# Channel mix: the current token's share of the blends moves from GpSimd to ScalarE in halves 1 and 2

## The chip, the cores and the metric

One NeuronCore of one Trainium2 chip runs the whole program. The metric is the device time of one execution in microseconds (us), here the median of three runs.

## What is computed

The program chains three layers: attention within hash buckets, a mixture of four attention experts, and a channel mix. The change touches only the last one, on x of 2 sequences by 768 tokens by 512 channels, with 1024 hidden channels:

```python
x_prev = np.concatenate([np.zeros((B, 1, D), dtype=np.float32), x[:, :-1, :]], axis=1)
xk = mu_k * x + (1.0 - mu_k) * x_prev
xr = mu_r * x + (1.0 - mu_r) * x_prev
k = np.maximum(xk @ w_k, 0.0)
v = k * k @ w_v
r = 1.0 / (1.0 + np.exp(-(xr @ w_r)))
return (r * v).astype(np.float32)
```

A "blend" below is one of xk and xr for one block of 128 channels; the "current token's share" of it is `mu * x`, the rest is `(1 - mu) * x_prev`.

## The kernel before, in words

The channel mix works on four halves of a sequence, p = 0 to 3, of 384 tokens each; channels lie on the 128 partitions, tokens along the free dimension. p = -1 stands for the work ahead of the first half. Every engine runs its own program (`step(p, i)`), in the order in which it is written, and the engines meet by semaphores. A half has three stages on TensorE:

- **k**: for each of 8 blocks f of 128 hidden channels, 12 matmuls (4 channel blocks by 3 products) into one of four banks. All products are made of a rounded high part and a remainder (`_h`, `_l`: hi by hi, lo by hi, hi by lo).
- **r**: for each of 3 blocks t of 128 tokens, 12 matmuls into one of two banks (`turned`). The third of a half waits in line 1426 for `sig_exp`: ScalarE must have emptied the bank of the first with its Exp (line 1471).
- **v**: for each of the 3 token blocks, 24 matmuls, on the squares.

Beside the k stage, the other engines take each f in the same order (the *f loop*). ScalarE: `relu` out of the bank (line 1461), the rounding of the square to `sq_h` (1464), the rounding of a blend to `m_h` (1455). VectorE: `sq` (relu times relu, 1521), `both` (the blend's second part added to the first, 1506), `sq_l` (remainder of the square, 1527), `m_l` (remainder of the blend, 1513). GpSimd: `now`, the current token's share (1364). The blends that are made in one half feed the products of the next: 8 in half 1 and 8 in half 2, one at each f (`extras`). Half 3 makes none. In half 0 there are 12, 4 of them beside its f loop and 8 beside its v stage (`r_extras`), and p = -1 makes 4, with `now` on ScalarE already (line 1479). `now` and `both` have two buffers each, so `now` waits for the `both` of two blends earlier. After its 8 rounds of the f loop ScalarE makes the Exp of the three r blocks, and VectorE the reciprocals and the last product (1534, 1536, 1541).

The functions that matter are `step` and `take_now` of GpSimd, `step` of ScalarE and `add_before` of VectorE.

Of the kernel before, what the change touches and what calls it, by code (L numbers as in the profile page):

```python
# [17 lines left out]
ACT = mybir.ActivationFunctionType  # L18
# [43 lines left out]
def lsh_moe_channel_mix(nc, qT, kT, v, proj, w_qk, w_vg, wo, mu_k, mu_r, w_k, w_v, w_r, out):  # L62
# [21 lines left out]
    with ExitStack() as whole:  # L84
        def sbw(name, shape, dt):
            return whole.enter_context(nc.sbuf_tensor(name, shape, dt))

        def sem(name):
            return whole.enter_context(nc.semaphore(name))
# [19 lines left out]
        mu = sbw("mu", [P, 2, DC], F32)  # L109
# [5 lines left out]
        LOT_POOL = LOT_V  # L115
# [23 lines left out]
        with ExitStack() as st:  # L139
            def sb(name, shape, dt):  # L140
                return st.enter_context(nc.sbuf_tensor(name, shape, dt))
# [1068 lines left out]
        with ExitStack() as st:  # L1210
# [14 lines left out]
            now = [sb(f"now{n}", [P, HALF], F32) for n in range(2)]  # L1225
# [12 lines left out]
            split_hi = sem("split_hi")  # L1238
            now_first = sem("now_first")
            now_ready = sem("now_ready")  # L1240
            both_ready = sem("both_ready")
            mix_hi = sem("mix_hi")
            mix_lo = sem("mix_lo")
# [13 lines left out]
            def lot_parts(n):  # L1257

                if n < LOT_R:
                    w = slice(n * P, (n + 1) * P)  # L1260
                    return wk_h[:, :, w], wk_l[:, :, w]
                if n < LOT_V:
                    return wr_h[:, n - LOT_R, :], wr_l[:, n - LOT_R, :]
                return wv_h[:, n - LOT_V, :], wv_l[:, n - LOT_V, :]

            def lot_raw(n):
                r = mlp_raw[n % RING][:, :]
                return r.rearrange("p (c n) -> p c n", n=P) if n < LOT_R else r
# [8 lines left out]
            def mix_list(p):  # L1277

                own = [(1, 0, c) for c in range(DC)] if p == -1 else [(0, 1, c) for c in range(DC)] if p == 0 else []
                ahead = [(1, a, c) for a in range(2) for c in range(DC)] if 0 <= p < G - 1 else []  # L1280
                return own + ahead
# [6 lines left out]
            def extras(p, f):  # L1288

                if p == 0:  # L1290
                    got = [("mix", (0, 1, MIX_R_AT.index(f)))] if f in MIX_R_AT else []
                    return got + [("lot", n) for n in range(LOT_PACE[f], LOT_PACE[f + 1])]
                return [("mix", mix_list(p)[f])] if p < G - 1 else []

            def r_extras(p, t):

                if p == 0:
                    got = [("lot", n) for n in range(LOT_PACE[FC + t], LOT_PACE[FC + t + 1])] if t < OT else []
                    ahead = [m for m in mix_list(0) if m[0] == 1]
                    return got + [("mix", m) for m in ahead[3 * (t - 2):3 * (t - 1)] if t >= 2]  # L1300
                return []

            def per_half(pick, by=1):
                return Count({p: pick(p) for p in H_STEPS}, by=by, passes=H_LOOPS)

            d_mix = per_half(mix_list)
            d_now = per_half(lambda p: mix_list(p) if p >= 0 else [])
            d_k = per_half(lambda p: list(range(FC)) if p >= 0 else [])
            d_t = per_half(lambda p: list(range(OT)) if p >= 0 else [])

# [8 lines left out]
            def tokens(p, m, i, before=0):  # L1319

                d, a, c = m
                seq, half = divmod(p + d, 2)
                at = half * HALF + 1 - before
                return xT[:, bass.ds(i * DC + (seq * DC + c), 1), at:at + HALF].rearrange("p a s -> p (a s)")

            def mix_before(p, m, back):

                n = d_mix.place[p, m] - back
                return d_mix.order[n] if n >= 0 else None
# [23 lines left out]
            @block.gpsimd  # L1353
            def _(pool):
                for t in range(OT):
                    pool.memset(res[:, t, :], 0.0).then_inc(res_free[t], 16)

                def take_now(p, m, i):

                    k = d_mix.place[p, m]  # L1360

                    b = mix_before(p, m, 2)
                    pool.wait_ge(both_ready, d_mix(*b, i))
                    pool.tensor_tensor(now[k % 2][:, :], tokens(p, m, i),  # L1364
                                       mu[:, m[1], m[2]:m[2] + 1].broadcast_to([P, HALF]), ALU.mult).then_inc(now_ready, 1)

                def split_lot(n):
                    hi_, lo_ = lot_parts(n)
                    pool.wait_ge(split_hi, n + 1)
                    pool.tensor_tensor(lo_, lot_raw(n), hi_.bitcast(F32), ALU.subtract).then_inc(split_lo_pool, 1)  # L1370

                def step(p, i):
                    for f in range(FC):
                        for kind, what in extras(p, f):
                            if kind == "mix":
                                take_now(p, what, i)
                            elif what >= LOT_POOL:
                                split_lot(what)
                    for t in range(2 * OT):
                        for kind, what in r_extras(p, t):  # L1380
                            if kind == "mix":
                                take_now(p, what, i)
                            elif what >= LOT_POOL:
                                split_lot(what)

                run_halves(pool, step)
# [59 lines left out]
            @block.scalar  # L1446
            def _(act):
                def split_lot(n):
                    act.wait_ge(mlp_loaded[n % RING], 16 * (n // RING + 1))
                    act.copy(lot_parts(n)[0], lot_raw(n)).then_inc(split_hi, 1)  # L1450

                def mix(p, m, i):
                    k = d_mix.place[p, m]
                    act.wait_ge(both_ready, d_mix(p, m, i))
                    act.copy(m_h[(p + m[0]) % 2][:, m[1], m[2], :], both[k % 2][:, :]).then_inc(mix_hi, 1)  # L1455

                def step(p, i):
                    for f in range(FC):
                        act.wait_ge(k_filled, d_k(p, f, i))

                        act.activation(relu[f % 2][:, :], k_bank[f % 4][:, 0:HALF], ACT.Relu).then_inc(relu_done, 1)  # L1461
                        act.wait_ge(sq_done, d_k(p, f, i))

                        act.copy(sq_h[:, f, :], sq[f % 2][:, :]).then_inc(sq_hi, 1)  # L1464
                        for kind, what in extras(p, f):
                            split_lot(what) if kind == "lot" else mix(p, what, i)
                    for t in range(2 * OT):
                        if t < OT:
                            act.wait_ge(r_filled, d_t(p, t, i))
                            act.wait_ge(res_free[t], i * 32 + 16 * (1 + p))  # L1470
                            act.activation(res[:, t, :], r_bank[(p * OT + t) % 2][:, 0:DM], ACT.Exp, scale=-1.0).then_inc(sig_exp, 1)
                        for kind, what in r_extras(p, t):
                            split_lot(what) if kind == "lot" else mix(p, what, i)

                act.wait_ge(mu_loaded, 32)
                for k, m in enumerate(mix_list(-1)):
                    if k >= 2:
                        act.wait_ge(both_ready, k - 1)
                    act.activation(now[k % 2][:, :], tokens(-1, m, 0), ACT.Copy,
                                   scale=mu[:, m[1], m[2]:m[2] + 1]).then_inc(now_first, 1)  # L1480
                    if k == 0:
                        split_lot(0)
                    if k >= 1:
                        mix(-1, mix_list(-1)[k - 1], 0)
                mix(-1, mix_list(-1)[-1], 0)
                split_lot(1)
                run_halves(act, step)

            @block.vector
            def _(dve):  # L1490
# [6 lines left out]
                def add_before(p, m, i):  # L1497

                    k = d_mix.place[p, m]
                    if k >= 2:  # L1500
                        dve.wait_ge(mix_lo, d_mix(*mix_before(p, m, 2), i))
                    if p == -1:
                        dve.wait_ge(now_first, k + 1)
                    else:
                        dve.wait_ge(now_ready, d_now(p, m, i))
                    dve.scalar_tensor_tensor(out=both[k % 2][:, :], in0=tokens(p, m, i, 1), scalar=one_mu[:, m[1], m[2]:m[2] + 1],  # L1506
                                             in1=now[k % 2][:, :], op0=ALU.mult, op1=ALU.add).then_inc(both_ready, 1)

# [95 lines left out]
```

## Time and profile before

| | before |
|---|---|
| median of 3 runs | 604.67 us (604.61 to 606.41) |
| the profiled execution's own time | 604.62 us |
| its span, first to last instruction | 602.8 us |
| mean granted TensorE clock | 0.982 |
| channel mix within the span | about 409.6 to 602.8 us |
| half 1 on TensorE, from its first k product | 467.31 to 514.20 us |
| half 2 | 514.20 to 557.27 us |
| GpSimd busy, whole span | 88.2 us, 29.8 of it in 28 `now` |

Engines are named in rows as PE (TensorE), DVE (VectorE), ACT (ScalarE) and POOL (GpSimd). A row of a timeline gives the start, the duration, the engine, the line, the operation, what it writes and reads, and in brackets how long the engine stood idle before it and what released it. Matmuls overlap, so their starts are compared, not their durations. An instruction on another engine also starts a little before the one ahead of it has ended.

### The profile page before, as it was taken

How to read it: one execution, taken by the hardware profiler on the slowest of the kernel's cores; microseconds unless marked ns; L12 is line 12 of the kernel's file. 1: busy time of each engine (PE TensorE's matmuls, PEld its weight loads, DVE VectorE, ACT ScalarE, POOL GpSimd, SP SyncE). 2: the span in 40 equal slices, each digit the busy share in tenths (PEclk: the TensorE clock that was granted, in tenths of full speed). 3: DMA queues.
4: the chain of work that ended last, by engine and by line, in shares of the span. 5: the costliest groups of instructions: out<-in, count | busy, mean ns of one | idle time of the engine just before them, and what ended most of it. 6: DMA issues, size and time to landing. Idle time of an engine off the chain costs nothing. (4 is left out here: it accounts for less than half of the span.)

```text
span 602.8 us, 9693 instructions
## 1 busy us (share of the span) xinstructions
PE 549.0 (91%) x3280; PEld 434.4 (72%) x3280; DVE 392.6 (65%) x776; ACT 325.7 (54%) x700; POOL 88.2 (15%) x92
## 2 busy tenths in 40 slices
PE   1769999999999999888989999986888989999997
PEld 0657777767776767487877878665766968978986
DVE  1587777777777786234444455647977995794472
ACT  2558788877888778334575645615652440440420
POOL 2060000000000020300141001012165430310000
PEclk9979999999999999989999999997999989999999
DMA  4573454454545451043222222001340000000001
GB/s 116 151 217 90 95 153 117 122 129 103 143 112 154 111 139 49 0 107 70 53 54 53 54 54 52 1 1 38 104 138 19 35 1 35 18 2 35 18 0 52
DMA packets 25618, 45.17 MB, mean 75 GB/s; under 512 B 4080, under 2 KB 11760, under 8 KB 25456
## 3 DMA queue, kind: packets, MB, share of 16 engines
q1 hardware_dynamic: 25584, 44.73, 28.2%
q8 instruction: 20, 0.33, 0.2%
q14 instruction: 14, 0.11, 0.1%
HBM read 17.97 MB, written 4.72 MB: 38 GB/s over the span
## 5 line engine op out<-in xcount | busy, mean ns | idle before, releaser
L628 DVE TENSOR_REDUCE smin<-score 128x1 f32<-128x768 f32 x96 | 91.9, 957 | 45.8 <-PE score L487 41.6
L562 ACT ACTIVATE prob<-score,sbias,ssc 128x768 f32<-128x768 f32 x96 | 95.4, 993 | 24.5 <-DVE sbias L631 21.5
L486 PE MATMUL score<-khh,qhl 128*128 128x384 f32 x192 | 76.1, 397 | 13.0 <-DMA qhl<-lo 8.1
L576 ACT COPY probT<-turned 128x384 f32<-128x384 f32 x144 | 63.9, 478 | 36.2 <-PE turned L499 36.2
L499 PE MATMUL turned<-ident,prob 128*128 128x128 f32 x576 | 80.9, 277 | 2.8 <-DVE probT L646 2.1
L499 PEld LDWEIGHTS turned<-ident,prob 128*128 128x128 f32 x576 | 70.1, 143 | 8.1 <-DVE probT L646 2.8
L519 PE MATMUL mixed<-probT,v_nat 128*64 128x384 f32 x360 | 67.8, 499 | 0.0
L487 PE MATMUL score<-klm,qm 128*128 128x384 f32 x192 | 66.8, 348 | 0.0
L486 PEld LDWEIGHTS score<-khh,qhl 128*128 128x128 f32 x192 | 37.5, 195 | 40.2 <-issue 33.3
L1395 PE MATMUL score<-m_h,wk_h 128*128 128x384 f32 x128 | 45.1, 353 | 8.0 <-DVE m_l L1513 4.2
L1395 PE MATMUL score<-m_l,wk_h 128*128 128x384 f32 x128 | 44.0, 343 | 0.0
L1395 PE MATMUL score<-m_h,wk_l 128*128 128x384 f32 x128 | 43.9, 343 | 0.0
L1186 DVE TENSOR_REDUCE e_smin<-score 128x1 f32<-128x128 f32 (+5 forms) x48 | 29.7, 620 | 20.7 <-PE score L982 20.6
L413 POOL TENSOR_TENSOR rinv_w<-ones,rinv 128x384 f32<-128x384 f32 x16 | 13.3, 829 | 187.9 <-DVE rinv L613 187.9
L1536 DVE RECIPROCAL res<-res 128x512 f32<-128x512 f32 x12 | 40.2, 3353 | 0.4
L1364 POOL TENSOR_TENSOR now<-xT,mu 128x384 f32<-128x384 f32 x28 | 29.8, 1065 | 65.1 <-DVE both L1506 65.1
L519 PEld LDWEIGHTS mixed<-probT,v_nat 128*64 128x64 f32 x360 | 21.9, 136 | 23.8 <-issue 23.8
L1461 ACT ACTIVATE relu<-score 128x384 f32<-128x384 f32 x32 | 15.6, 487 | 43.1 <-PE score L1395 43.1
L487 PEld LDWEIGHTS score<-klm,qm 128*128 128x128 f32 x192 | 37.9, 197 | 0.0
L1104 ACT ACTIVATE e_prob<-score,e_smin 128x128 f32<-128x128 f32 (+5 forms) x48 | 30.6, 637 | 10.3 <-DVE e_smin L1186 9.2
L1464 ACT CAST sq_h<-sq 128x384 fp32r<-128x384 f32 x32 | 16.4, 514 | 30.8 <-DVE sq L1521 30.8
L1395 PEld LDWEIGHTS score<-m_h,wk_h 128*128 128x128 f32 x128 | 24.6, 192 | 11.1 <-DVE wk_l L1495 5.4
(153 smaller groups left out, 1168.6 us busy)
## 6 DMA issues: line engine op xcount, KB each, us to landing
khh<-qhl SPq DMA_DIRECT2D x32, 192.0 KB, 3.2
qk<-in_qT_dram SPq DMA_DIRECT2D x16, 192.0 KB, 3.4
qk<-in_kT_dram SPq DMA_DIRECT2D x16, 192.0 KB, 3.4
qm<-qhl SPq DMA_DIRECT2D x16, 192.0 KB, 3.5
klm<-lo SPq DMA_DIRECT2D x16, 192.0 KB, 4.0
qhl<-lo SPq DMA_DIRECT2D x16, 192.0 KB
v_nat<-in_v_dram SPq DMA_DIRECT2D x8, 384.0 KB, 3.2
out_dram<-res SPq DMA_DIRECT2D x12, 256.0 KB, 2.0
```

The lines of the kernel that those rows point to most:

```text
L486: pe.matmul(o, qhl[h][:, w], khh[h][:, cols(n)], start=True, stop=False)
L487: ins = pe.matmul(o, qm[h][:, w], klm[h][:, cols(n)], start=False, stop=True)
L499: ins = pe.transpose(turned[half][:, j * P:(j + 1) * P], prob[s % 2][:, half, j * P:(j + 1) * P], ident[:, :])
L519: ins = pe.matmul(mix_bank(p, half)[hh * D:(hh + 1) * D, 0:HALF], v_nat[pp][:, hh, j, :], probT[pp][hh][:, j, cols(half)], start=(j == 0), ...
L562: act.activation(prob[s % 2][:, :, :], score[s % 2][:, :, 0:HALF], ACT.Exp, bias=sbias[:, s % 2, :], scale=ssc[:, s % 2, :], accum_out=ssu ...
L576: act.copy(*turned_copy(p, s, half)).then_inc(probT_act, 1)
L628: dve.tensor_reduce(smin[:, b, :], score[b][:, :, 0:HALF], AX.XY, ALU.min).then_inc(min_ready, 1)
L1104: act.activation(e_prob[s % 2][:, 0:n], flat(s % 2)[:, 0:n], ACT.Exp, bias=e_smin[:, s % 2, :], scale=-1.0, accum_out=e_ssum[g % 2][:, h, ...
L1186: dve.tensor_reduce(e_smin[:, s % 2, :], flat(s % 2)[:, 0:n], AX.X, ALU.min).then_inc(e_min, 1)
L1364: pool.tensor_tensor(now[k % 2][:, :], tokens(p, m, i), mu[:, m[1], m[2]:m[2] + 1].broadcast_to([P, HALF]), ALU.mult).then_inc(now_ready, 1)
L1395: ins = pe.matmul(o, a, b, start=(first and n == 3 * len(pairs) - 1), stop=(last and n == 0))
L1536: dve.reciprocal(res[:, t, :], res[:, t, :]).then_inc(sig_done, 1)
```

## The change

In halves 1 and 2, `now` is made by ScalarE: a new `take_now` in its program, called between `relu` and `sq_h` of each f, as an ACTIVATE with function Copy and `mu` as scale per partition, counted by a semaphore of its own. GpSimd keeps the 12 `now` of half 0 and skips the 16 others. VectorE's `both` waits for the new semaphore from half 1 on.

```diff
-            d_now = per_half(lambda p: mix_list(p) if p >= 0 else [])
+            d_now = per_half(lambda p: mix_list(p) if p == 0 else [])
+            d_now_act = per_half(lambda p: mix_list(p) if p >= 1 else [])
...
 # GpSimd, step(p, i), at both places
-                            if kind == "mix":
+                            if kind == "mix" and p == 0:
                                 take_now(p, what, i)
-                            elif what >= LOT_POOL:
+                            elif kind == "lot" and what >= LOT_POOL:
                                 split_lot(what)
...
 # ScalarE
+                def take_now(p, m, i):
+
+                    k = d_mix.place[p, m]
+                    act.wait_ge(both_ready, d_mix(*mix_before(p, m, 2), i))
+                    act.activation(now[k % 2][:, :], tokens(p, m, i), ACT.Copy,
+                                   scale=mu[:, m[1], m[2]:m[2] + 1]).then_inc(now_act_ready, 1)
+
                 def step(p, i):
                     for f in range(FC):
                         act.wait_ge(k_filled, d_k(p, f, i))
 
                         act.activation(relu[f % 2][:, :], k_bank[f % 4][:, 0:HALF], ACT.Relu).then_inc(relu_done, 1)
+                        for kind, what in extras(p, f):
+                            if kind == "mix" and p >= 1:
+                                take_now(p, what, i)
                         act.wait_ge(sq_done, d_k(p, f, i))
...
 # VectorE, add_before
                     if p == -1:
                         dve.wait_ge(now_first, k + 1)
+                    elif p == 0:
+                        dve.wait_ge(now_ready, d_now(p, m, i))
                     else:
-                        dve.wait_ge(now_ready, d_now(p, m, i))
+                        dve.wait_ge(now_act_ready, d_now_act(p, m, i))
```

ScalarE, before, the head of half 1 behind the branch that opens the loop over halves 1 and 2:

```order
L1314 UNCONDITIONAL_BRANCH
L1461 ACTIVATE relu<-score 128x384
L1464 CAST sq_h<-sq 128x384
L1455 CAST m_h<-both 128x384
L1461 ACTIVATE relu<-score 128x384
L1464 CAST sq_h<-sq 128x384
```

and the same place after the change:

```order
L1316 UNCONDITIONAL_BRANCH
L1470 ACTIVATE relu<-score 128x384
L1463 ACTIVATE now<-xT,mu 128x384
L1476 CAST sq_h<-sq 128x384
L1457 CAST m_h<-both 128x384
L1470 ACTIVATE relu<-score 128x384
L1463 ACTIVATE now<-xT,mu 128x384
```

Each f has four ScalarE instructions in place of three, the new one behind `relu` and ahead of `sq_h`.

GpSimd, before, the whole of its channel mix:

```order
L1356 MEMSET res 128x512 x3
L1364 TENSOR_TENSOR now<-xT,mu 128x384 x4
L1370 TENSOR_TENSOR wv_l<-mlp_raw,wv_h 128x512 x8
L1364 TENSOR_TENSOR now<-xT,mu 128x384 x8
L1314 UNCONDITIONAL_BRANCH
L1364 TENSOR_TENSOR now<-xT,mu 128x384 x16
```

and after the change:

```order
L1358 MEMSET res 128x512 x3
L1366 TENSOR_TENSOR now<-xT,mu 128x384 x4
L1372 TENSOR_TENSOR wv_l<-mlp_raw,wv_h 128x512 x8
L1366 TENSOR_TENSOR now<-xT,mu 128x384 x8
L1316 UNCONDITIONAL_BRANCH
L1316 REGISTER_ALU
```

The 16 of halves 1 and 2 are gone; nothing else of GpSimd moves.

## Rows read from the trace of the kernel before

**Rows 1.** The page's first part: busy time of each engine, whole span.

```profile
PE 549.0 (91%) x3280; PEld 434.4 (72%) x3280; DVE 392.6 (65%) x776; ACT 325.7 (54%) x700; POOL 88.2 (15%) x92
```

**Rows 2.** Windows of halves 1 and 2: length; busy (instructions) by engine; clock; DMA.

```profile
467.31:514.20 46.89, 43.89 (x205) 38.31 (x204) 36.96 (x46) 13.94 (x29) 11.36 (x10) 0.96 0.06 23
514.20:557.27 43.07, 42.09 (x206) 36.88 (x205) 33.11 (x41) 13.05 (x27) 7.30 (x6) 1.00 0.05 19
```

**Rows 3.** Waits of TensorE, 461 to 557 us: total, times, longest.

```profile
PE turned L1395 <- ACT res L1471: 4.0, 2, 3.0
```

**Rows 4.** TensorE's timeline, around the third r product of half 1.

```profile
484.28 0.39 PE L1395 MATMUL turned<-wr_h,m_h 128*128 128x512 f32 x1
...
489.63 0.40 PE L1395 MATMUL turned<-wr_l,m_h 128*128 128x512 f32 x1
493.03 0.79 PE L1395 MATMUL turned<-wr_h,m_h 128*128 128x512 f32 x1 [3.00 <-ACT res L1471]
...
497.40 0.40 PE L1395 MATMUL mixed<-wv_h,sq_h 128*128 128x512 f32 x1
```

**Rows 5.** TensorE's timeline, around the third r product of half 2.

```profile
530.84 0.39 PE L1395 MATMUL turned<-wr_h,m_h 128*128 128x512 f32 x1
...
536.20 0.40 PE L1395 MATMUL turned<-wr_l,m_h 128*128 128x512 f32 x1
537.57 0.50 PE L1395 MATMUL turned<-wr_h,m_h 128*128 128x512 f32 x1 [0.98 <-ACT res L1471]
...
540.47 0.40 PE L1395 MATMUL side<-wv_h,sq_h 128*128 128x512 f32 x1
```

**Rows 6.** VectorE's timeline, half 1: first and last `sq`, first last product.

```profile
471.92 0.54 DVE L1521 TENSOR_TENSOR sq<-relu 128x384 f32<-128x384 f32 x1
...
490.86 0.55 DVE L1521 TENSOR_TENSOR sq<-relu 128x384 f32<-128x384 f32 x1
...
504.62 0.63 DVE L1541 TENSOR_TENSOR res<-mixed,res 128x512 f32<-128x512 f32 x1
```

**Rows 7.** VectorE's timeline, half 2: first `sq`, then f = 5 to 7.

```profile
517.00 0.56 DVE L1521 TENSOR_TENSOR sq<-relu 128x384 f32<-128x384 f32 x1 [1.91 <-ACT relu L1461]
...
530.55 0.55 DVE L1521 TENSOR_TENSOR sq<-relu 128x384 f32<-128x384 f32 x1
...
532.21 1.13 DVE L1513 TENSOR_TENSOR m_l<-both,m_h 128x384 fp32r<-128x384 f32 x1
533.26 0.55 DVE L1521 TENSOR_TENSOR sq<-relu 128x384 f32<-128x384 f32 x1
533.73 0.61 DVE L1506 SCALAR_TENSOR_TENSOR both<-xT,one_mu,now 128x384 f32<-128x384 f32 x1
534.39 0.56 DVE L1527 TENSOR_TENSOR sq_l<-sq,sq_h 128x384 fp32r<-128x384 f32 x1
534.92 0.56 DVE L1513 TENSOR_TENSOR m_l<-both,m_h 128x384 fp32r<-128x384 f32 x1
535.39 0.55 DVE L1521 TENSOR_TENSOR sq<-relu 128x384 f32<-128x384 f32 x1
```

**Rows 8.** GpSimd's timeline, half 2: the last `now` of the program.

```profile
531.71 1.22 POOL L1364 TENSOR_TENSOR now<-xT,mu 128x384 f32<-128x384 f32 x1 [1.49 <-DVE both L1506]
```

**Rows 9.** ScalarE's timeline, half 2: `m_h` of f = 6 and the next `relu`.

```profile
534.37 0.52 ACT L1455 CAST m_h<-both 128x384 fp32r<-128x384 f32 x1
534.79 0.49 ACT L1461 ACTIVATE relu<-score 128x384 f32<-128x384 f32 x1
```

**Rows 10.** Instructions of three lines, duration in ns min/median/max (L1513 from 471 us).

```profile
L1479 ACT ACTIVATE now<-xT,mu x4: 610/611/614, 409.6 to 412.6; 128x384 f32<-128x384 f32 x4
L1364 POOL TENSOR_TENSOR now<-xT,mu x28: 815/1212/1219, 413.3 to 531.7; 128x384 f32<-128x384 f32 x28
L1513 DVE TENSOR_TENSOR m_l<-both,m_h x16: 559/1128/1133, 470.7 to 534.9; 128x384 fp32r<-128x384 f32 x16
```

**Rows 11.** Groups of ScalarE's instructions, whole span: the load of its function table.

```profile
L582 ACT ACT_TABLE_LOAD x1 | 1.3, 1283 | 0.7 <-PEq L1590 0.7
```

More of the change, by code:

```diff
@@ L1240, in lsh_moe_channel_mix @@
             now_ready = sem("now_ready")
+            now_act_ready = sem("now_act_ready")
             both_ready = sem("both_ready")
@@ L1380, in step @@
                         for kind, what in r_extras(p, t):
-                            if kind == "mix":
+                            if kind == "mix" and p == 0:
                                 take_now(p, what, i)
-                            elif what >= LOT_POOL:
+                            elif kind == "lot" and what >= LOT_POOL:
                                 split_lot(what)
@@ L1472, in step @@
                         for kind, what in r_extras(p, t):
+                            if kind == "mix" and p >= 1:
+                                take_now(p, what, i)
                             split_lot(what) if kind == "lot" else mix(p, what, i)
```

## The prediction

> **What bounds the kernel now.** The busy shares come first: TensorE is at 91% and GpSimd at 15% [rows 1]. That alone says that taking work from GpSimd saves nothing of its own; what counts is whom its work delays. Cutting the channel mix into halves shows where TensorE is not fed: half 1 takes 46.89 us with 43.89 of it busy and a clock of 0.96, half 2 takes 43.07 [rows 2], although both have the same matmuls. TensorE's waits in these halves name one releaser of weight: twice, 4.0 us in all, the r product waited for ScalarE's Exp, once 3.0 us and once about 1 [rows 3]. That is the third r product, which needs the bank of the first.
>
> TensorE's timeline prices both places. In half 1 the second r product starts its last matmul at 489.63. The 23 steps from 484.28 take 0.233 us each, so the third could start at 489.86. It starts at 493.03, and its 12 matmuls take until 497.40, 4.37 us in place of 12 x 0.233 = 2.79 [rows 4]: after the gap the granted clock is at the lower of its two levels, 1.2 in place of 2.4 GHz, for a while, which the clock of 0.96 in the window reflects [rows 2]. In half 2 it could start at 536.43 and starts at 537.57, and takes 2.90 us: a gap of 1.1 us costs hardly any clock [rows 5].
>
> Why is the Exp late? It stands behind the eight rounds of the f loop, and there VectorE sets the pace. In half 1 its `sq` starts at 471.92 for f = 0 and at 490.86 for f = 7, which is 2.71 us a round [rows 6], while TensorE needs (530.84 - 514.20) / 8 = 2.08 for its k block (the first of these is where half 2 starts in its window) [rows 2, 5]. In half 2 two rounds stand side by side. From 530.55 to 533.26 a round takes 2.71, with an `m_l` of 1.13; from 533.26 to 535.39 it takes 2.13, with an `m_l` of 0.56, and nothing else in it differs [rows 7]. In the first of them GpSimd's `now` runs from 531.71 to 532.93, over the start of `m_l`; it is GpSimd's last, and in the round behind it GpSimd is idle [rows 8]. Of 16 `m_l` the median takes 1128 ns and the least 559 [rows 10]. So `now` on GpSimd holds up an `m_l` of VectorE, and 0.58 us a round is its price.
>
> **The change part by part.**
>
> *Removed: 16 `now` on GpSimd.* Median 1.21 us each [rows 10]. Nothing of that duration is on the path; its side effect is. Without it `m_l` takes 0.56 and VectorE's round 2.13 us. The 12 `now` of half 0 stay, so nothing ahead of 467.31 moves by this. GpSimd has no other work in halves 1 and 2 that could take the place, and no DMA is issued or passed.
>
> *Added: 16 `now` on ScalarE.* The price is a row of this kernel: the same instruction, made for p = -1, takes 0.61 us [rows 10]. ScalarE has room for it: it is busy 13.94 us of 46.89 in half 1 [rows 2], and 16 x 0.61 = 9.8 us over both halves is added. But it stands ahead of `sq_h`, so the question is whether ScalarE and VectorE together form a slower round. The loop of dependences is `relu`, `now`, `both`, `m_h`, next `relu`. `m_h` to `relu` is 0.42 from start to start, 0.10 less than `m_h` lasts [rows 9]; by the same overlap `relu` to `now` is 0.49 - 0.09 = 0.40. `now` takes 0.61 and `both` 0.61 [rows 7, 10], with 0.03 for each handoff to another engine (`both` ends at 534.34, `m_h` starts at 534.37) [rows 7, 9]. Sum: 0.40 + 0.61 + 0.03 + 0.61 + 0.03 + 0.42 = 2.10. VectorE's own 2.13 is still the longer. I take 2.13. What waits behind `now` on ScalarE is `sq_h`: `now` ends 0.52 after `relu` has, and `sq`, which `sq_h` needs, takes 0.55 [rows 7], so `sq_h` loses nothing. The wait inside `now` is for a `both` two blends back, long past.
>
> *The new wait of `both`.* It replaces one with another; VectorE has none more.
>
> *Sum, half 1.* `sq` of f = 7 starts at 471.92 + 7 x 2.13 = 486.83. From that `sq` to the third r product was 493.03 - 490.86 = 2.17 [rows 4, 6], so the Exp is done at 489.00, and TensorE arrives at 489.86: the gap closes with 0.86 us to spare. Gain 493.03 - 489.86 = 3.17 for the gap and 4.37 - 2.79 = 1.58 for the clock, together 4.75.
>
> *Half 2.* It starts 4.75 earlier. First `sq` at 517.00 - 4.75 = 512.25, the eighth 14.91 later at 527.16, Exp done 535.39 to 537.57 = 2.18 behind that [rows 5, 7], at 529.34; TensorE arrives at 536.43 - 4.75 = 531.68. The gap closes with 2.34 to spare. Gain 1.14 + 0.11 = 1.25.
>
> *What is late next?* The third v product of each half waits for VectorE's first product L1541, which in half 1 starts 13.76 after the eighth `sq` [rows 6]: at 486.83 + 13.76 = 500.59. TensorE wants that bank two v products of 24 x 0.233 behind the third r product, at 489.86 + 2.79 + 11.18 = 503.83, so 3 us are to spare. Then TensorE is fed without a gap, and nothing further is to be had there.
>
> The sum is 6.00 us: 604.62 of the profiled execution becomes 598.62. The median of the runs shown is 0.05 above that execution, so I predict **598.7**. Bounds: the k stage of half 1 took 484.28 - 467.31 = 16.97 us, that of half 2 16.64 [rows 2, 4, 5]. I can't tell why; if half 1 went as half 2 another 0.3 would be gained, and the other way round 0.3 lost. That and a row or two read wrongly make 597.8 to 599.5 the forecast's own range.
>
> **The rivals.**
>
> *ScalarE's `now` is slower inside the loop.* Half 1 closes its gap up to a round of (489.86 - 2.17 - 471.92) / 7 = 2.25 us, so up to a `now` of 0.76; half 2 up to (531.68 - 2.18 - 512.25) / 7 = 2.46. The nearest other prices for this work are GpSimd's, 0.82 and 1.21 [rows 10]. At 0.82 the round is 2.31 and half 1 loses 0.4: 599.1. At 1.0 the round is 2.49, half 1 loses 1.7, half 2 0.2: about 600.6, or 602.2 if the clock falls again in the gap. At 1.21 it is 2.70 and nothing is left, 604.7. For it speaks only that `now` never stood between `relu` and `sq_h`; against it four rows within 4 ns [rows 10].
>
> *`m_l` is long by itself*, say by its place in the loop, and GpSimd only happens to run then. Then the round stays 2.71, ScalarE's loop of 2.10 hides inside it, and the time is 604.7. Against it stand the two rounds of half 2, alike but for GpSimd.
>
> *Slower: a reload of ScalarE's function table.* `now` puts a scaled Copy between Relu and the casts, 16 times. If the change of function needed a load, the nearest row is the one load of the trace, 1.28 us [rows 11]. The round becomes 2.10 + 1.28 = 3.38. In half 1 the Exp is done at 471.92 + 23.66 + 2.17 = 497.75, 4.7 later than now; in half 2 7 x (3.38 - 2.63) = 5.3 later (2.63 is its present mean from 517.00 to 535.39), and the low clock comes there too, 1.5. Together 11.5, about 616. It decides from a `now` of some 1.2 us upward. Against it: the only load stands at the program's start, and the scaled Copy of p = -1 ran among casts and Relu without one [rows 10, 11]. The order of the changed program has no second load either.
> The Trainium skill, "ScalarE: Activation LUTs", section "Rules for kernel authors", says to budget about 2.7 us for every switch to another table set; by that figure the round would be 4.8 and the time near 635, an estimate. Its section "Table sets: the hidden batching unit" puts cheap functions such as relu and copy into every set, so that no switch arises; the single load in this trace agrees.
>
> **How the numbers follow.** Forecast 0.84, a slower `now` 0.08, no change in `m_l` 0.04, table loads 0.04. A measurement of this kernel can tell about 0.3%, 1.8 us, from no change. Faster by more than that: the forecast and three quarters of the first rival, 0.90. Within it: the rest of that rival and the second, 0.06. Slower: 0.04. The range of 597.8 to 601.2 holds the forecast and the milder half of the first rival.
>
> **What the profile would show.** Right: 12 `now` left on GpSimd, its busy time near 69 us; 16 on ScalarE at 0.61; every `m_l` of halves 1 and 2 at 0.56; `sq` to `sq` 2.13; no wait of TensorE for the Exp; half 1 from 467.31 to 509.45 and half 2 to 551.3, both at a clock of 1.00. Wrong: an `m_l` over 1 us with GpSimd idle, a round over 2.25, a load of a table within the loop, or a new wait of TensorE in the v stage.

## The result and the profile after

| | before | after |
|---|---|---|
| median | 606.96 us (604.4 to 609.78, 20 runs) | 600.95 us (598.17 to 604.05, 20 runs) |
| ratio to before | 1 | 0.9909, 95% interval 0.9892 to 0.9927 |
| profiled execution, its span | 604.62, 602.8 | 599.61, 597.8 |
| first k product to half 1 (half 0) | 54.57 | 54.56 |
| half 1 on TensorE | 46.89 | 42.15 |
| half 2 on TensorE | 43.07 | 42.16 |
| mean granted clock | 0.982 | 0.986 |

The kernel became 0.9% faster, 6.0 us between the medians. The windows of halves 1 and 2 (length; busy time and instructions of TensorE, its weight loads, VectorE, ScalarE, GpSimd; clock; DMA share; GB/s), the answer to [rows 2]:

```profile
467.96:510.11 42.15, 42.15 (x205) 37.26 (x204) 32.43 (x46) 18.10 (x37) 0.00 (x0) 1.00 0.07 25
510.11:552.27 42.16, 42.16 (x206) 37.25 (x205) 30.18 (x41) 17.28 (x35) 0.00 (x0) 1.00 0.05 20
```

TensorE is busy in every moment of both, at a clock of 1.00, and GpSimd does nothing. TensorE's waits from 440 us on (who waited for whom: total, times, longest) all lie in half 0; the wait for ScalarE's Exp of [rows 3] is gone:

```profile
PE turned L1397 <- DVE wr_l L1509: 1.9, 1, 1.9
PE side L1397 <- DVE res L1557: 1.7, 1, 1.7
PE side L1397 <- POOL wv_l L1372: 0.2, 1, 0.2
```

In TensorE's timeline the third r product of half 1 follows the second without a gap and lasts 493.31 - 490.51 = 2.80 us, not 4.37 as in [rows 4]:

```profile
490.28 0.40 PE L1397 MATMUL turned<-wr_l,m_h 128*128 128x512 f32 x1
490.51 0.40 PE L1397 MATMUL turned<-wr_h,m_h 128*128 128x512 f32 x1
...
493.31 0.40 PE L1397 MATMUL mixed<-wv_h,sq_h 128*128 128x512 f32 x1
```

One round of the f loop on VectorE, to hold against [rows 7]:

```profile
474.34 0.55 DVE L1537 TENSOR_TENSOR sq<-relu 128x384 f32<-128x384 f32 x1
474.83 0.62 DVE L1522 SCALAR_TENSOR_TENSOR both<-xT,one_mu,now 128x384 f32<-128x384 f32 x1
475.47 0.56 DVE L1543 TENSOR_TENSOR sq_l<-sq,sq_h 128x384 fp32r<-128x384 f32 x1
476.03 0.56 DVE L1529 TENSOR_TENSOR m_l<-both,m_h 128x384 fp32r<-128x384 f32 x1
476.50 0.55 DVE L1537 TENSOR_TENSOR sq<-relu 128x384 f32<-128x384 f32 x1
```

and the same round on ScalarE:

```profile
473.74 0.49 ACT L1470 ACTIVATE relu<-score 128x384 f32<-128x384 f32 x1
474.12 0.61 ACT L1463 ACTIVATE now<-xT,mu 128x384 f32<-128x384 f32 x1
474.93 0.51 ACT L1476 CAST sq_h<-sq 128x384 fp32r<-128x384 f32 x1 [0.20 <-DVE sq L1537]
475.48 0.51 ACT L1457 CAST m_h<-both 128x384 fp32r<-128x384 f32 x1
475.90 0.49 ACT L1470 ACTIVATE relu<-score 128x384 f32<-128x384 f32 x1
```

`m_l` takes 0.56, and six of the seven rounds of half 1 take 2.16 us in place of 2.71. The chain can be read off: `relu` to `now` 0.38, `now` 0.61, 0.10 until `both` starts, `both` 0.62, 0.03, `m_h` to the next `relu` 0.42; together 2.16. By line (duration in ns min/median/max, first and last start), the new `now`, `m_l` from 471 us on, and what GpSimd has left:

```profile
L1463 ACT ACTIVATE now<-xT,mu x16: 603/606/608, 471.4 to 528.0; 128x384 f32<-128x384 f32 x16
L1529 DVE TENSOR_TENSOR m_l<-both,m_h x17: 557/559/561, 471.1 to 529.9; 128x384 fp32r<-128x384 f32 x17
L1366 POOL TENSOR_TENSOR now<-xT,mu x12: 817/828/1217, 414.0 to 466.5; 128x384 f32<-128x384 f32 x12
```

### The profile page after: what moved, and what is told of

Read it like the earlier page. It is cut to its first block and busy times, and to the rows that moved or that the text cites. A ratio compares the mean times of both kernels' runs of the same rounds, so it can differ in the third digit from the quotient of the medians.

```text
span 597.8 us, 9693 instructions
## 1 busy us (share of the span) xinstructions
PE 547.5 (92%) x3280; PEld 433.9 (73%) x3280; DVE 385.2 (64%) x776; ACT 334.4 (56%) x716; POOL 69.9 (12%) x76
## 5 line engine op out<-in xcount | busy, mean ns | idle before, releaser
L1089 ACT COPY e_pT<-turned 128x384 f32<-128x384 f32 (+2 forms) x48 | 20.4, 426 | 17.4 <-PE turned L994 17.2
L1172 DVE TENSOR_TENSOR e_lo<-side,e_kk 128x384 fp32r<-128x384 f32 x16 | 8.9, 558 | 31.0 <-ACT e_kk L1082 30.9
```

Source lines behind the costliest of these rows:

```text
L1089: act.copy(*turned_to(g, s, 0)).then_inc(e_pT_act, 1)
```

## The experiments

The theory: GpSimd's `now` holds up VectorE's `m_l`; that lengthens the round, the late Exp starves TensorE, and the gap costs clock on top. The rivals: `now` is merely ready sooner; any work of GpSimd does it; the two halves are not two separate terms. "Half 0" below is the time from its first k product to the first of half 1.

| run | half 0 | half 1 | half 2 | ratio to before, 95% interval |
|---|---|---|---|---|
| the change | 54.56 | 42.15 | 42.16 | 0.9909 (0.9892 to 0.9927) |
| e1_twin | 55.26 | 46.96 | 43.15 | 0.9996 (0.9974 to 1.0018) |
| e2_memset | 57.30 | 42.15 | 42.16 | 0.9904 (0.9869 to 0.9940) |
| e3_half1 | 57.29 | 41.83 | 43.11 | 0.9927 (0.9901 to 0.9953) |
| e4_twice | 54.60 | 46.30 | 44.01 | 0.9990 (0.9970 to 1.0011) |
| after_again | 54.62 | 41.83 | 41.83 | 0.9917 (0.9883 to 0.9950) |
| e5_scalar | 53.41 | 42.84 | 42.15 | 0.9885 (0.9850 to 0.9920) |
| e6_all | 54.50 | 41.83 | 41.84 | 0.9850 (0.9818 to 0.9883) |
| e7_all_late | 51.50 | 42.25 | 42.15 | 0.9828 (0.9795 to 0.9861) |
| e8_late | 52.98 | 43.34 | 41.83 | 0.9899 (0.9866 to 0.9932) |

**GpSimd does the work again, for nobody.** Edit to the changed kernel:

```diff
 # GpSimd, in halves 1 and 2
...
+    pool.wait_ge(both_ready, d_mix(*mix_before(p, m, 2), i))
+    pool.tensor_tensor(twin[k % 2][:, :], tokens(p, m, i),
+                       mu[:, m[1], m[2]:m[2] + 1].broadcast_to([P, HALF]), ALU.mult).then_inc(twin_done, 1)
```

> ScalarE makes `now` as in the changed kernel, and GpSimd makes the same 16 products again in halves 1 and 2, at the old waits, into a buffer that nobody reads. Theory (GpSimd's instruction holds up `m_l` on VectorE): `m_l` is back at 1.07 to 1.13 us, a round of the f loop at 2.7, the third r product of half 1 waits about 3 us for the Exp, and nearly the whole gain is gone: ratio to the kernel before 0.998 to 1.003. Rival (the gain comes from `now` being ready sooner, or from fewer waits between engines): `m_l` 0.56, round 2.16, ratio 0.990 to 0.992 as with the change.

The gain is gone, 0.9996, and both halves are back at their old lengths. VectorE's and GpSimd's timelines show the collision with `now` on ScalarE:

```profile
480.05 0.56 DVE L1558 TENSOR_TENSOR sq_l<-sq,sq_h 128x384 fp32r<-128x384 f32 x1
480.58 1.13 DVE L1544 TENSOR_TENSOR m_l<-both,m_h 128x384 fp32r<-128x384 f32 x1
481.63 0.55 DVE L1552 TENSOR_TENSOR sq<-relu 128x384 f32<-128x384 f32 x1
...
480.15 1.15 POOL L1379 TENSOR_TENSOR twin<-xT,mu 128x384 f32<-128x384 f32 x1 [1.56 <-DVE both L1537]
```

No other engine waits for `twin`, and still `m_l` takes 1.13. So it is the side effect of the instruction on VectorE that counts, and not when `now` is ready.

**GpSimd writes as long and reads nothing.** Edit to the run before, with `twin` widened to 3 x 384 columns:

```diff
-    pool.tensor_tensor(twin[k % 2][:, :], tokens(p, m, i),
-                       mu[:, m[1], m[2]:m[2] + 1].broadcast_to([P, HALF]), ALU.mult).then_inc(twin_done, 1)
+    pool.memset(twin[k % 2][:, :], 0.0).then_inc(twin_done, 1)
```

> As the run before, but GpSimd fills a buffer of 3 x 384 columns with zeros instead, some 1.1 us by the fills of the trace (512 columns in 0.49): it writes as long as `now` did and reads nothing. Theory (what collides is GpSimd's reading of SBUF beside VectorE's two inputs): `m_l` 0.56, round 2.16, ratio 0.990 to 0.992. Rival (any access of GpSimd holds up VectorE): `m_l` about 1.1, ratio 0.998 to 1.003.

The halves are those of the change, to 0.01 us. GpSimd and VectorE, one round:

```profile
479.75 1.07 POOL L1379 MEMSET twin<- 128x1152 f32 x1 [1.09 <-DVE both L1536]
...
480.21 0.56 DVE L1543 TENSOR_TENSOR m_l<-both,m_h 128x384 fp32r<-128x384 f32 x1
```

`m_l` runs wholly within the fill and takes its 0.56. So GpSimd costs nothing here while it is busy with a fill; it does while it reads tensors beside `m_l`.

**Half 1 alone.** Edit to the changed kernel:

```diff
-            d_now = per_half(lambda p: mix_list(p) if p == 0 else [])
-            d_now_act = per_half(lambda p: mix_list(p) if p >= 1 else [])
+            d_now = per_half(lambda p: mix_list(p) if p in (0, 2) else [])
+            d_now_act = per_half(lambda p: mix_list(p) if p == 1 else [])
```

with the conditions in the three programs to match.

> The change in half 1 alone; half 2 keeps `now` on GpSimd. Theory: half 1 takes 42.1 us at a clock of 1.00, half 2 its old 43.1 to 43.4, with a wait of TensorE of about 1 us for the Exp; 4.7 of the 6.0 us, so a ratio of 0.992 to 0.9935. Rival (the two halves share one gain, or half 2 was to give most): half 2 over 44, or half 1 not at 42.1.

In half 1 TensorE no longer waits for the Exp; half 2 has 43.11, as before, with one wait of 0.7 us for the Exp. By these windows the two terms are separate. The ratio, 0.9927, lies where four fifths of the gain should, but its interval holds the change's 0.9909 too and can't tell the two apart.

**`now` twice on ScalarE.** Edit to the changed kernel:

```diff
 # ScalarE, take_now
...
+                    act.activation(twin[k % 2][:, :], tokens(p, m, i), ACT.Copy,
+                                   scale=mu[:, m[1], m[2]:m[2] + 1]).then_inc(twin_done, 1)
                     act.activation(now[k % 2][:, :], tokens(p, m, i), ACT.Copy,
                                    scale=mu[:, m[1], m[2]:m[2] + 1]).then_inc(now_act_ready, 1)
```

> The changed kernel with every `now` of halves 1 and 2 made twice on ScalarE, once into a buffer that nobody reads. It measures what the margin behind ScalarE is worth. Theory (the round is the chain relu, now, both, m_h, and 2.25 us is what half 1 bears): the round grows by 0.52 from 2.16 to 2.68, with `m_l` still at 0.56; the third r product of half 1 waits about 2.5 us and that of half 2 about 1.2; time 4 to 5.5 us over the change, ratio 0.998 to 1.001. Rival (VectorE alone sets the round, and ScalarE has slack): round under 2.3, ratio 0.990 to 0.992.

The round is 479.27 - 476.60 = 2.67, and VectorE now waits for `now` in it (VectorE, then ScalarE):

```profile
476.60 0.55 DVE L1546 TENSOR_TENSOR sq<-relu 128x384 f32<-128x384 f32 x1
477.60 0.62 DVE L1531 SCALAR_TENSOR_TENSOR both<-xT,one_mu,now 128x384 f32<-128x384 f32 x1 [0.45 <-ACT now L1472]
...
479.27 0.55 DVE L1546 TENSOR_TENSOR sq<-relu 128x384 f32<-128x384 f32 x1
...
476.38 0.61 ACT L1470 ACTIVATE twin<-xT,mu 128x384 f32<-128x384 f32 x1
476.89 0.61 ACT L1472 ACTIVATE now<-xT,mu 128x384 f32<-128x384 f32 x1
```

The Exp is late again, by the waits of TensorE:

```profile
PE turned L1399 <- ACT res L1492: 4.3, 2, 2.7
```

2.7 and 1.6 us, and the third r product of half 1 takes 4.60 by the chain of waits. 0.51 us more on ScalarE in each round costs the whole gain, although ScalarE is busy only 21.24 us of the 46.30. Order and dependence decide, not its load.

**The change once more**, beside the three that follow.

> The changed kernel once more, beside the runs that follow. Half 1 and half 2 at 42.15 us each, ratio to the kernel before 0.990 to 0.992.

Half 1 and half 2 took 41.83 each, 0.32 less than expected, the ratio 0.9917.

**One tensor input in place of two**, in the kernel before, nothing on ScalarE:

```diff
-                    pool.tensor_tensor(now[k % 2][:, :], tokens(p, m, i),
-                                       mu[:, m[1], m[2]:m[2] + 1].broadcast_to([P, HALF]), ALU.mult).then_inc(now_ready, 1)
+                    pool.tensor_scalar(now[k % 2][:, :], tokens(p, m, i), mu[:, m[1], m[2]:m[2] + 1], None,
+                                       ALU.mult).then_inc(now_ready, 1)
```

> The kernel before, with GpSimd's `now` written as a product with one tensor input and mu as scalar per partition, in place of a product of two tensor inputs. Theory (VectorE's `m_l` waits as long as GpSimd's instruction reads): the instruction is shorter than 0.82 us when alone, `m_l` grows by that less, 0.9 to 1.0 us, and the round is about 2.5; half 1 waits about 2 us less, ratio 0.994 to 0.998. Rival (an instruction of one input does not collide at all): `m_l` 0.56 and the ratio of the change, 0.990 to 0.992. Or it is no shorter: ratio 1.0.

The theory was wrong in its mechanism. The instruction is not shorter but longer, 1.25 us at least and 1.63 in the rounds, and `m_l` takes 0.89, more than its 0.56, all the same (VectorE, then GpSimd):

```profile
476.21 0.56 DVE L1527 TENSOR_TENSOR sq_l<-sq,sq_h 128x384 fp32r<-128x384 f32 x1
476.74 0.89 DVE L1513 TENSOR_TENSOR m_l<-both,m_h 128x384 fp32r<-128x384 f32 x1
477.55 0.55 DVE L1521 TENSOR_TENSOR sq<-relu 128x384 f32<-128x384 f32 x1
...
476.25 1.63 POOL L1364 TENSOR_SCALAR now<-xT,mu 128x384 f32<-128x384 f32 x1 [0.84 <-DVE both L1506]
```

The hold-up thus does not go with how long GpSimd's instruction lasts. `m_l` grew by 0.57 us beside a product of two tensors, by 0.33 beside one with one tensor, by 0.00 beside a fill. In the tail of half 0 the product of one tensor does not hold up `m_l` at all (GpSimd, VectorE):

```profile
459.04 1.25 POOL L1364 TENSOR_SCALAR now<-xT,mu 128x384 f32<-128x384 f32 x1 [0.42 <-DVE both L1506]
...
459.53 0.56 DVE L1513 TENSOR_TENSOR m_l<-both,m_h 128x384 fp32r<-128x384 f32 x1 [0.58 <-ACT m_h L1455]
```

`m_l` starts 0.49 us after GpSimd in both places, but in the f loop GpSimd meets `sq_l` first and takes 0.38 us longer. That fits a hold that lasts only while the inputs are read, but the reading itself is not seen in a trace, so this stays an inference. The Trainium skill, "SBUF — State Buffer", section "SBUF: two separate sides", makes a shared pair of ports an exclusive lock between a VectorE instruction with two inputs in SBUF and a GpSimd instruction that reads SBUF: the one that starts first holds it for its whole instruction. That both are held up agrees with the product of two tensors (GpSimd's takes 1.22 us beside VectorE [rows 8], 0.82 at best [rows 10]); "for its whole instruction" does not agree with `m_l` running inside one of 1.25 us, if the profile's start and end of GpSimd's instruction are taken as they stand.

In time this one edit can't be told from the change: half 0 is 1.2 us shorter, half 1 waits 0.4 us for its Exp, and the ratio is 0.9885. A round takes 2.47 us there, more than the 2.25 that half 1 bears by the prediction, but the first `sq` of half 1 starts 3.70 us after its first k product and not 4.61, since `m_l` is no longer held up in the tail of half 0.

**All 28 `now` on ScalarE, and the blends of half 0's tail later.** In half 0 TensorE's waits are for VectorE too (1.9 and 1.7 us of them stand above), so the change was carried there, with `now` two blends ahead in the tail. Edit to the changed kernel, with GpSimd's `take_now` gone and the conditions in the three programs to match:

```diff
 # ScalarE, tail of half 0
...
+                            for m in ahead[:2] if n == 0 else []:
+                                take_now(p, m, i)
+                            mix(p, what, i)
+                            for m in ahead[n + 2:n + 3]:
+                                take_now(p, m, i)
```

> The change carried to half 0 too: all 28 `now` on ScalarE, in the tail of half 0 two blends ahead of `m_h`. Theory (half 0 is bound by VectorE, whose `m_l` is held up there too, by about 0.5 us in four rounds of the f loop and 0.18 in eight of the tail): half 1 begins 1.5 to 2.5 us earlier, and halves 1 and 2 stay at 42.15; ratio 0.986 to 0.988. Rival (in half 0 ScalarE, with its rounding of weights, or the loads of weights set the pace): ratio as with the change, 0.990 to 0.992, or a little slower than it.

The ratio, 0.9850, is a little better than the theory's 0.986 to 0.988, which its interval holds. The profiled execution shows the gain in part: half 0's k stage is 1.06 us shorter than the change's, but half 0 took 54.50, because in that execution its first r product took 4.63 us, mostly at the lower clock (3.08 in the profile of the change). These 1.55 us hide the gain there. Then the second part:

```diff
-                    return got + [("mix", m) for m in ahead[3 * (t - 2):3 * (t - 1)] if t >= 2]
+                    return got + [("mix", m) for m in ahead[3 * (t - 3):3 * (t - 2)] if t >= 3]
```

> As the run before, and in the tail of half 0 the blends stand behind VectorE's first product (L1541 in the kernel before), no longer ahead of it: TensorE waited 1.7 us there for its bank. Theory: that wait is gone, half 1 begins 1.7 us earlier still, and its Exp remains covered; ratio 0.983 to 0.986. Rival (the later blends delay half 1's f loop, and the gap before its third r product opens again): a wait of TensorE for the Exp of 1 to 2 us, ratio as in the run before.

Half 0 takes 51.50, its first r product 3.08 again, the wait for VectorE's product (1.7 us with the change, 1.2 in e6_all) is gone, and what TensorE waits for from 440 us on is

```profile
PE side L1383 <- POOL wv_l L1362: 0.2, 1, 0.2
PE turned L1383 <- ACT res L1469: 0.2, 1, 0.2
```

At 0.9828 (median 596.36 us) it beats both kernels; its interval ends below that of the change. From that of e6_all (median 598.30 us) it isn't clear. The second part alone:

> The changed kernel with only the later place of the blends in the tail of half 0; `now` of half 0 stays on GpSimd. Theory (the 1.7 us wait of TensorE for VectorE's first product goes whoever makes `now`, and GpSimd's hold on `m_l` in the tail, 0.18 us, delays half 1's f loop by little): half 0 from its first k product to that of half 1 is 1.5 to 2 us shorter than the 54.6 us of the changed kernel, half 1 waits up to 1 us for its Exp; ratio to the kernel before 0.986 to 0.990. Rival (the gain of the run with both came from ScalarE's `now` in half 0 alone): half 0 stays at 54.6, ratio 0.990 to 0.992.

Half 0 is 1.6 us shorter, and half 1 gives 1.2 of it back: TensorE comes earlier than the f loop, and the wait for the Exp reopens at 1.2 us. The ratio, 0.9899, can't be told from the change's. By the windows the later blends thus pay only together with `now` on ScalarE in half 0 (half 1 took 42.25 there); the ratios alone don't show it.

## Why the prediction was right in its mechanism, and wrong in its time

**The mechanism held step by step.** `m_l` is long because of GpSimd (e1_twin and e2_memset show it, the prediction had argued it from two neighbouring rounds); it falls to 0.56. The Exp's wait goes in both halves, and TensorE's clock stays at 1.00. Half 1 was to begin 42.14 before half 2 and takes 42.15. No new wait came up in the v stages of halves 1 and 2, and the table of functions is loaded once, as before. Half 1 carries the larger term, as e3_half1 shows. The rival of a slower `now` is priced rightly too: e4_twice makes it real, and 0.51 us more lose everything.

**What failed, first: the level.** The step that failed is the base of the sum. "The median of the runs shown is 0.05 above that execution, so I predict 598.7" took three runs for the kernel. Their 604.67 lay at the low end: 20 runs of before have 606.96, 2.29 us more. So the median of 600.95 lies 2.25 above 598.7, and outside "the forecast's own range" of 597.8 to 599.5. That it falls within the wider 597.8 to 601.2 is luck: the upper part was there for a slower `now`, and `now` took 0.61 as predicted. The range was made of what the change could do, and held nothing for the spread of the kernel itself, 5.4 us over the 20 runs of before. "About 0.3% can be told from no change" was too good for a few runs: six on one side left plus or minus 0.36% (e2_memset), 20 on each side 0.18%.

The change itself was 6.01 us between the medians where the sum said 6.00, and by the ratio 0.91% where 0.99% was forecast. The size is right, but the agreement to 0.01 is luck: 0.18% is 1.1 us. In the two profiled executions halves 1 and 2 gave 4.74 and 0.91, together 5.65, and the whole time 5.01 (604.62 to 599.61): half 1 began 0.65 late, at 467.96, because half 0 already began 0.66 late, at 413.40; what lies before it differs from execution to execution.

**Second: what sets the round.** "Sum: 2.10. VectorE's own 2.13 is still the longer" is the wrong way round. The chain through ScalarE measures 2.16 and sets the pace, because `now` to `both` takes 0.10 and not the 0.03 taken from the handoff of `both` to `m_h`. It cost no time here, but it is the term that would have counted with less margin. The margin of half 1 was 0.86 us by the sum; in the profile the Exp ends at 488.88 + 0.59 = 489.47 and TensorE arrives at 490.51, 1.04 later. It is no smaller in spite of the longer round, because of a gain that the prediction left out. It kept the first `sq` of half 1 at 471.92, 4.61 us after the half's first k product; it starts at 4.25. Before, GpSimd's first two `now` for half 1 fell beside the last two `m_l` of half 0 and lengthened them to 0.73 and 0.74; after the change they take 0.56 (before, GpSimd and VectorE, then after):

```profile
470.16 0.83 POOL L1364 TENSOR_TENSOR now<-xT,mu 128x384 f32<-128x384 f32 x1 [1.02 <-DVE both L1506]
470.66 0.74 DVE L1513 TENSOR_TENSOR m_l<-both,m_h 128x384 fp32r<-128x384 f32 x1 [0.58 <-ACT m_h L1455]
...
471.13 0.56 DVE L1529 TENSOR_TENSOR m_l<-both,m_h 128x384 fp32r<-128x384 f32 x1 [0.58 <-ACT m_h L1457]
471.61 0.68 DVE L1557 TENSOR_TENSOR res<-side,res 128x512 f32<-128x512 f32 x1
472.21 0.55 DVE L1537 TENSOR_TENSOR sq<-relu 128x384 f32<-128x384 f32 x1
...
488.88 0.59 ACT L1483 ACTIVATE res<-turned 128x512 f32<-128x512 f32 x1
```

**Third, small: the k stage.** Half 2 took 42.16, not 41.83, because its k stage ran at 16.96 us. The prediction had left this open. Halves take either 16.64 or 16.96 for the same 96 matmuls, within one program (both in before), and after_again had three of the shorter kind. No run here says why.

## What to carry to other kernels

An engine that nobody waits for may still be expensive: look for an instruction of another engine that takes twice its usual time in some rounds, and lay the idle engine's timeline beside it. Before work is moved into a tight loop, add up the loop of dependences that it joins, with the handoffs of that very pair of engines; the share of busy time says nothing of it. Count a gap on TensorE with the slow clock behind it: here 3.2 us of gap cost 1.6 more. Take the level of a forecast from enough runs to see the kernel's own spread, and put that spread into the range.

## What the runs showed of the hardware that was not expected

Half 0 and what lies before it vary from execution to execution far more than the change's own halves. The first `now` of the channel mix starts between 409.65 and 413.25 us in the profiles, and half 0 takes 54.56 in the change's profile and 57.30 in e2_memset's, although their instructions there are the same (windows of half 0, the change first):

```profile
413.40:467.96 54.56, 46.76 (x204) 38.24 (x205) 44.62 (x60) 26.19 (x51) 21.59 (x20) 0.95 0.27 82
...
414.85:472.15 57.30, 48.94 (x205) 40.23 (x205) 44.71 (x60) 26.13 (x51) 21.55 (x20) 0.91 0.25 78
```

The clock differs, 0.95 against 0.91: in the longer one the first r product of half 0, behind the same wait of 1.9 us for the weights, takes 4.64 us, mostly at the lower clock, in place of 3.08. By the chain of waits (start and length, the change first):

```profile
440.17 3.08 PE turned L1397 x12
...
442.81 4.64 PE turned L1411 x12
```

The k stage ahead of it is 1.2 us longer too. A gap of about 1.9 us there is sometimes followed by the lower clock, in three of the eleven profiles, and sometimes not. Those of 0.2 to 1.6 us before the third r product of half 1 or 2 never were (3.06 or 3.07 us for its 12 matmuls by the chain of waits), and those of 2.7 to 3.0 always were (4.53 to 4.61).
